# Two taps at a time in column tiles for batch 1, and a new order of work in the kernel's opening

## The edit

- Batch 1's main channels are loaded into four half tiles: for each half of 64 channels, rows 0 to 63 hold them with the halo, rows 64 to 127 the same one token later. TensorE mixes two taps in one matmul of 128 rows and 64 columns; four such steps for each half write the two column tiles of `mixed_pe`. The coefficient tiles (`pair_diag`) are 128x64, eight of them, built by ScalarE from two stacked identities. Four small matmuls spread the taps for them.
- Two more warm-up matmuls stand ahead of this mixing.
- The two sums of exponentials are computed together on GpSimd, with one reciprocal for both, right behind batch 0's last tap.
- On VectorE `x_lo` of batch 0 comes one tap of the remaining channels earlier and the low weights of pieces 0 and 1 come behind it; on ScalarE the high weights of pieces 2 to 4 come behind both `x_hi`.
- `first_pair` runs the remaining channels pass by pass over both tiles instead of tile by tile, and batch 0's low weights last.
- Loads of `xraw_rem` and of the weights' remaining channels are one transfer where they were two.

```diff
+        built = shared[:].rearrange("p b t -> p (b t)")
+        stacked = built[:, 0:REM]
+        pair_diag = built[:, REM:9 * REM].rearrange("p (k n c) -> p k n c", n=2, c=REM)
+        two_taps = [g[n][:].rearrange("p b t -> p (b t)")[:, 0:HALO + T] for n in range(2)]
+        spread_pair = acc[:, 0, 0:16].rearrange("p (n k) -> p n k", n=2)
...
# loads (SyncE)
-                for t in range(B):
-                    sp.dma_start(xraw[:, t, HALO:], x[0:P, t, 0:T]).then_inc(x_first_loaded[t], 16)
-                for t in range(B):
-                    sp.dma_start(xraw_rem[t * REM:(t + 1) * REM, HALO:], x[P:D, t, 0:T]).then_inc(x_rem_first_loaded, 16)
+                sp.dma_start(xraw[:, 0, HALO:], x[0:P, 0, 0:T]).then_inc(x_first_loaded[0], 16)
+                sp.dma_start(xraw_rem[:, HALO:], x[P:D, :, 0:T].rearrange("c t n -> t c n")).then_inc(x_rem_first_loaded, 16)
+                for n in range(2):
+                    for later in range(2):
+                        sp.dma_start(two_taps[n][later * REM:(later + 1) * REM, HALO - later:],
+                                     x[n * REM:(n + 1) * REM, 1, 0:T + later]).then_inc(x_first_loaded[1], 16)
...
# ScalarE
-            act.wait_ge(taps_step, 3)
-            act.wait_ge(ident_step, 2)
-            for k in range(TAPS):
-                if k == 2:
-                    act.wait_ge(rem_taps_spread, 1)
-                    nc.scalar.activation(taps[:, 1, 0:TAPS], spread_rem, ACT.Copy).then_inc(rem_taps_ready, 1)
-                nc.scalar.activation(diag[:, k, :], ident, ACT.Copy, scale=taps[:, 0, k:k + 1]).then_inc(diag_done, 1)
+            act.wait_ge(pair_taps_spread, 1)
+            nc.scalar.activation(pair_taps[:, :, 0:TAPS], spread_pair[:, :, 0:TAPS], ACT.Copy).then_inc(pair_taps_ready, 1)
+            act.wait_ge(rem_taps_spread, 1)
+            nc.scalar.activation(taps[:, 1, 0:TAPS], spread_rem, ACT.Copy).then_inc(rem_taps_ready, 1)
+            act.wait_ge(pair_taps_ready, 1)
+            act.wait_ge(ident_step, 3)
+            for k in range(4):
+                for n in range(2):
+                    nc.scalar.activation(pair_diag[:, k, n, :], stacked, ACT.Copy,
+                                         scale=pair_taps[:, n, 2 * k:2 * k + 1]).then_inc(diag_done, 1)
...
-            for n in range(4):
+            for n in range(2):
                 weights_hi(0, n)
             act.wait_ge(first_mix, TAPS)
             act.wait_ge(sums_ready, 1)
             nc.scalar.activation(X2[0][:, 0, :], mixed[:, 0, :], ACT.Copy,
                                  scale=taps[:, 0, TAPS:TAPS + 1]).then_inc(x_hi_done[0], 1)
-            weights_hi(0, 4)
-            weights_hi(0, 5)
             act.wait_ge(mixed_pe_done, 1)
             nc.scalar.activation(X2[0][:, 1, :], mixed_pe, ACT.Copy,
                                  scale=taps[:, 0, TAPS:TAPS + 1]).then_inc(mixed_pe_hi, 1)
+            for n in range(2, 5):
+                weights_hi(0, n)
             act.wait_ge(first_rem_mix, TAPS - 1)
-            act.wait_ge(sums_ready, 2)
             nc.scalar.activation(X2[2][:, 0, :], mixed_rem[:], ACT.Copy,
                                  scale=taps[:, 1, TAPS:TAPS + 1]).then_inc(x_rem_hi_done[0], 1)
+            weights_hi(0, 5)
             weights_hi(0, 6)
...
# VectorE
             for k in range(4, TAPS):
                 mix_first(k)
+                if k == TAPS - 1:
+                    dve.wait_ge(sum_step, 5)
+                    nc.vector.reciprocal(taps[:, :, TAPS], tsum[:]).then_inc(sums_ready, 1)
                 mix_first_rem(k - 3)
-            dve.wait_ge(sum_step, 5)
-            nc.vector.reciprocal(taps[:, 0, TAPS:TAPS + 1], tsum[:, 0:1]).then_inc(sums_ready, 1)
-            weights_lo(0, 0)
             mix_first_rem(4)
-            weights_lo(0, 1)
-            mix_first_rem(5)
-            dve.wait_ge(sum_step, 10)
-            nc.vector.reciprocal(taps[:, 1, TAPS:TAPS + 1], tsum[:, 1:2]).then_inc(sums_ready, 1)
             dve.wait_ge(x_hi_done[0], 1)
             nc.vector.scalar_tensor_tensor(X2[1][:, 0, :], ...).then_inc(x_lo_done[0], 1)
+            weights_lo(0, 0)
+            mix_first_rem(5)
             mix_first_rem(6)
             dve.wait_ge(mixed_pe_hi, 1)
             nc.vector.scalar_tensor_tensor(X2[1][:, 1, :], ...).then_inc(mixed_pe_lo, 1)
+            weights_lo(0, 1)
...
# TensorE, mixing
+            warm_up(2 * P)
+            warm_up(2 * P)
+            pe.wait_ge(x_first_loaded[1], 64)
+            pe.wait_ge(pair_halo_cleared, 4)
+            for k in range(4):
+                for n in range(2):
+                    pe.wait_ge(diag_done, 2 * k + n + 1)
+                    last = nc.tensor.matmul(mixed_pe[n * REM:(n + 1) * REM], pair_diag[:, k, n, :],
+                                            two_taps[n][:, 2 * k:2 * k + T], start=(k == 0), stop=(k == 3))
...
# TensorE, first_pair
+                for t, (hi_ready_0, lo_ready_0) in enumerate(((x_hi_done[0], x_lo_done[0]), (mixed_pe_hi, mixed_pe_lo))):
+                    up = [(up_hi, hi, hi_ready_0, 1), (up_hi, lo, lo_ready_0, 1), (up_lo, hi, w1_lo_done, lo_count(0))]
+                    if t == 1:
+                        up = [up[0], up[2], up[1]]
+                    for n, (w, v, done, count) in enumerate(up):
+                        pe.wait_ge(done, count)
+                        for j in range(2):
+                            last = nc.tensor.matmul(first_h[j][:, t, :], w[0][:, cols[j]], v[:, t, :],
+                                                    start=(n == 0), stop=False)
+                last.then_inc(first_pass, 1)
+                pe.wait_ge(first_pass, 1)
+                for n, (w, part, done, count) in enumerate(((up_rem_hi, 0, x_rem_hi_done[0], 1),
+                                                            (up_rem_lo, 0, w1_lo_done, lo_count(1)),
+                                                            (up_rem_hi, 1, x_rem_lo_done[0], 1))):
+                    pe.wait_ge(done, count)
+                    for j in range(2):
                         for t, rows in enumerate(HALVES):
                             last = nc.tensor.matmul(first_h[j][:, t, :], w[0][rows, cols[j]], rem[rows, part, :],
                                                     start=False, stop=(n == 2))
-                    last.then_inc(h_ready, 1)
+                        if n == 2:
+                            last.then_inc(h_ready, 1)
```

More of the change, by code:

```diff
@@ L56, in sem @@
             return ctx.enter_context(nc.semaphore(name))
-        head_taps = sb("head_taps", [HEADS, TAPS])
+        head_taps = sb("head_taps", [HEADS, TAPS + 1])
         tmax = sb("tmax", [HEADS, 1])
         tsum = sb("tsum", [P, 2])
-        three = sb("three", [P, 3])
+        three = sb("three", [P, 2, 3])
         head_of = sb("head_of", [HEADS, P + 2 * REM])
         taps = sb("taps", [P, 2, 8])
+        pair_taps = sb("pair_taps", [P, 2, 8])
         per_row = sb("per_row", [P, 3])
@@ L68, in build @@
         xraw_rem = sb("xraw_rem", [P, HALO + T])
-        spare = sb("spare", [P, 144])
+        spare = sb("spare", [P, 120])
         up_hi = [sb(f"up_hi{n}", [P, FF], F32R) for n in (1, 2)]
@@ L105, in build @@
         acc_rem = ps("acc_rem", [P, B, T])
-        diag = shared[:].rearrange("p b t -> p (b t)")[:, 0:TAPS * P].rearrange("p (k c) -> p k c", c=P)
-        ident = shared[:].rearrange("p b t -> p (b t)")[:, TAPS * P:(TAPS + 1) * P]
+        built = shared[:].rearrange("p b t -> p (b t)")
+        stacked = built[:, 0:REM]
+        pair_diag = built[:, REM:9 * REM].rearrange("p (k n c) -> p k n c", n=2, c=REM)
+        two_taps = [g[n][:].rearrange("p b t -> p (b t)")[:, 0:HALO + T] for n in range(2)]
         mixed_pe = h[1][:, 1, :]
@@ L128, in build @@
         diag_done = sem("diag_done")
+        pair_taps_spread = sem("pair_taps_spread")
+        pair_taps_ready = sem("pair_taps_ready")
+        pair_halo_cleared = sem("pair_halo_cleared")
+        last_tap_cleared = sem("last_tap_cleared")
         mixed_pe_done = sem("mixed_pe_done")
@@ L229, in piece_source @@
             if kind == "up_rem":
-                return [(w_in[P:D, a:b], slice(0, REM)), (w_in[P:D, a:b], slice(REM, P))]
+                return [(w_in[P:D, a:b].unsqueeze(0).to_broadcast([2, REM, b - a]), slice(0, P))]
             return [(w_out[a * P:b * P, :].rearrange("(c p) d -> p c d", p=P), slice(0, P))]
@@ L279, in load_x @@
                 sp.dma_start(xraw[:], src[0:P]).then_inc(x_loaded, 16)
-                for t in range(B):
-                    sp.dma_start(xraw_rem[t * REM:(t + 1) * REM, :], src[P:D, t, :]).then_inc(x_loaded, 16)
+                sp.dma_start(xraw_rem[:], src[P:D].rearrange("c t n -> t c n")).then_inc(x_loaded, 16)
             def load_w(layer, n):
@@ L342, in _ @@
         def _(pool):
+            nc.gpsimd.memset(head_taps[:, TAPS:], 0.0).then_inc(last_tap_cleared, 1)
             nc.gpsimd.memset(head_of[:], 1.0).then_inc(head_of_step, 1)
@@ L354, in _ @@
```

(60 more changed lines are left out.)

## The computation

```python
# x: (2, 4096, 192), weight: (8, 7); 24 channels share a head's taps
w = np.exp(weight - max); w = w / (sum(w) + 1e-9)
out[b, s, h, g] = sum_k w[h, k] * x_pad[b, s + k, h, g]        # 6 zeros ahead of the sequence
x = out.reshape(8192, 192)
h = x @ moe_w_in                                                # 192 -> 2048
g = where(h >= 1, h, where(h <= -1, 0, (h + 1)**2 / 4))
x = g @ moe_w_out                                               # 2048 -> 192
h = x @ moe2_w_in
g = s * max(h, 0)**2 + b
return g @ moe2_w_out
```

## Baseline

| | us |
|---|---|
| median of three runs | 1122.0 |
| the profiled execution's own time | 1122.05 |
| its span in the profile | 1119.9 |
| TensorE busy | 1114.1 (99%) |
| VectorE busy | 855.1 (76%) |
| ScalarE busy | 691.9 (62%) |
| GpSimd busy | 12.7 (1%) |

### Profiler output for the unedited kernel

The page is one execution under the profiler, slowest core; times in us unless marked ns, Lnnn a source line. Parts: engine busy times, 40 slices in busy tenths (PEclk is TensorE's granted clock), DMA queues, the critical chain, the costliest instruction groups (busy, mean ns, idle before and its releaser), DMA issues.

```text
span 1119.9 us, 22859 instructions
## 1 busy us (share of the span) xinstructions
PE 1114.1 (99%) x9718; PEld 916.0 (82%) x9718; DVE 855.1 (76%) x773; ACT 691.9 (62%) x691; POOL 12.7 (1%) x29
## 2 busy tenths in 40 slices
PE   9999999999999999999999999999999999999998
PEld 6888888888888888888888888888888888888887
DVE  8999878776787778867778777787767877766655
ACT  7878755576655665566654666556656566665554
POOL 4000000000000000000000000000000000000000
PEclk9999999999999999999999999999999999999999
DMA  5022100100000000010000100001000000000000
GB/s 168 22 67 67 30 1 1 30 30 1 1 1 30 29 1 1 1 34 25 1 1 2 57 1 1 1 27 32 1 1 1 1 29 1 1 1 1 29 1 29
DMA packets 13044, 21.30 MB, mean 19 GB/s; under 512 B 1184, under 2 KB 5792, under 8 KB 12960
## 3 DMA queue, kind: packets, MB, share of 16 engines
q1 hardware_dynamic: 12880, 19.99, 5.9%
q0 software_dynamic: 64, 0.00, 0.0%
q10 hardware_dynamic: 16, 0.00, 0.0%
HBM read 13.70 MB, written 6.29 MB: 18 GB/s over the span
## 4 chain that ended last, share of the span: by engine, by line
PE 99%; DVE 1%; ACT 0%; issue 0%; ACTq 0%
PE h L913 31%; PE acc L1006 31%; PE acc_rem L1017 20%; PE h L926 15%; DVE mixed L725 0%; DVE mixed_rem L735 0%; PE acc L1035 0%; PE acc_rem L1038 0%; ACT L538 0%; PE acc L960 0%; PE acc L1096 0%; PE acc_rem L1096 0%; DVE x_lo L836 0%; PE h L1143 0%; ACTq L536 0%
## 5 line engine op out<-in xcount | busy, mean ns | idle before, releaser
L633 DVE SCALAR_TENSOR_TENSOR g<-r,per_row,h 128x1024 f32<-128x1024 f32 x128 | 161.9, 1278 | 94.2 <-ACT r L416 94.2
L439 ACT ACTIVATE g_hi<-g,per_row 128x1024 fp32r<-128x1024 f32 x127 | 146.4, 1153 | 114.3 <-PE acc_rem L1017 105.0
L413 ACT ACTIVATE r<-h,per_row 128x1024 f32<-128x1024 f32 x126 | 136.1, 1113 | 113.5 <-PE h L926 113.1
L416 ACT ACTIVATE r<-h 128x1024 f32<-128x1024 f32 x128 | 127.4, 1025 | 127.0 <-PE h L926 123.5
L913 PE MATMUL h<-x_rem,up_rem_hi 64*128 64x512 f32 x1016 | 197.8, 386 | 0.0
L1006 PE MATMUL acc<-g_lo,dn_hi 64*128 64x512 f32 x1012 | 197.0, 386 | 0.0
L1006 PE MATMUL acc<-g_hi,dn_hi 64*128 64x512 f32 x1012 | 197.0, 386 | 0.0
L1006 PE MATMUL acc<-g_hi,dn_lo 64*128 64x512 f32 x1012 | 197.0, 386 | 0.0
L1017 PE MATMUL acc_rem<-g_hi,dn_rem 64*128 64x512 f32 x1012 | 197.0, 386 | 0.0
L1017 PE MATMUL acc_rem<-g_lo,dn_rem 64*128 64x512 f32 x1012 | 197.0, 386 | 0.0
L657 DVE SCALAR_TENSOR_TENSOR g_lo<-g,per_row,g_hi 128x1024 fp32r<-128x1024 f32 x127 | 162.7, 1281 | 35.0 <-ACT g_hi L439 34.9
(11 more groups left out here) (184 smaller groups left out, 1377.4 us busy)
## 6 DMA issues: line engine op xcount, KB each, us to landing
xraw<-in_x SPq DMA_DIRECT2D x7, 518.0 KB, 4.3
out<-res SPq DMA_DIRECT2D x7, 512.0 KB, 3.2
stage<-in_moe_w_out SPq DMA_DIRECT2D x6, 384.0 KB, 3.4
xraw_rem<-in_x SPq DMA_DIRECT2D x14, 129.5 KB, 4.0
out<-shared SPq DMA_DIRECT2D x7, 256.0 KB, 3.4
stage<-in_moe_w_in SPq DMA_DIRECT2D x6, 256.0 KB, 4.7
stage<-in_moe_w_in SPq DMA_DIRECT2D x2, 512.0 KB, 5.1
xraw<-in_x SPq DMA_DIRECT2D x2, 256.0 KB, 2.8
```

The lines of the kernel that those rows point to most:

```text
L413: nc.scalar.activation(r[k][:], h[k][:], ACT.Relu, scale=0.5, bias=half[:, 0:1]).then_inc(r_ready if two else relu_done[k], 1)
L416: nc.scalar.activation(r[k][:], h[k][:], ACT.Relu).then_inc(r_ready, 1)
L439: nc.scalar.activation(dst[:], g[k][:], ACT.Identity, bias=shift[:, 0:1]).then_inc(hi_ready, 1)
L633: nc.vector.scalar_tensor_tensor(g[k][:], r[k][:], scale[:, 0:1], h[k][:], ALU.mult, ALU.mult).then_inc(h_used, 1)
```

## Measured

Run time went up by 1.7%.

The changed kernel takes 1141.74 us (median of five runs, 1139.48 to 1142.61) against 1122.02 before: 1.0172 times as long, with a 95% interval of 1.0161 to 1.0184. The span grew from 1119.9 to 1140.8 us. The forecast was 1122.1 us, with 1120.8 to 1123.4 as the range.

What follows compares the result with a forecast made beforehand. TensorE runs almost without a gap from 14 us, with VectorE the limit before that; only the run's start and new gaps count. 1122.0 - 0.2 saved + 0.3 of new wait = 1122.1 us, range 1120.8 to 1123.4.

Steps and rivals of the forecast that it cites:

- mixed_rem's first tap: Opening, ScalarE: the tap ends near 8.1 us instead of 6.73, behind two tap copies and eight narrow coefficient copies.
- TensorE's mixing is not on the path, and ends 1 to 1.5 us earlier: Opening, TensorE: half as many column-tile passes end the mixing earlier than 12.14 us, which releases nothing that is late.
- The rest of the sum: Opening to g_hi: the estimates for copies, VectorE's wait, the reciprocal and g_hi, giving 0.2 us saved against 0.3 lost.
- The narrow copies: ScalarE, opening: eight narrow coefficient copies and two tap copies at 0.25 us each, 2.0 us, begun near 5.3 us.
- 0.6 us of wait: VectorE, opening: it wants mixed_rem's first tap at 7.46 us and waits some 0.6 us for it.
- The reciprocal's gain: VectorE, opening: the reciprocal ahead of one mixing step starts x_hi about 0.66 us earlier.
- the two cancel: Opening: the reciprocal's 0.66 us and VectorE's 0.6 us wait cancel, so x_hi starts near 11.0 us as before.
- g_hi came 0.2 us late: Behind the first pair: both tiles end together in pass-by-pass order, so TensorE waits about 0.3 us more for g_hi.
- The way to 1120.9 us: Strongest way to the faster side: x_rem's first tap comes in time, both gains are kept, and the time is 1120.9 us.
- its own two terms: Gains in the 1120.9 us case: 0.66 us from the reciprocal and the 0.6 us wait for x_lo.

## Afterwards

### Why the prediction was wrong

The main cause, stated outright: the change rewrote the loads of the 64 remaining channels as single transfers whose outermost dimension has two entries, and such a transfer ran alone at 51 GB/s with a DMA share of 0.13, two engines' worth of 16. With those loads split again and everything else kept, the kernel took 1123.6 us instead of 1141.7, so they are 18.1 of the 19.7 us. In the kernel before, the same merging alone cost 14.0 us (1136.0); the other 4 us arise only together with the rest of the change, and how is open.

- **The step that failed first: a term for the loads that the sum did not have.** The prediction let mixed_rem's first tap end near 8.1 us, limited by ScalarE's copies alone. It ended at 12.08 (11.36 + 0.72), for its 256 KB had not landed (with this load split the tap started at 6.76). The sum had terms for ScalarE, VectorE and TensorE and put the transfers at nothing without a reason; the diff listed the merged loads. The trace before showed that they were tight: a 512 KB load took 4.1 us to land, the DMA share was 0.91 from 8 to 10 us, and ScalarE already waited 1.13 us for an `up_rem` piece. No row of it showed what the order of the dimensions does. In the opening the merged load took longer than the estimated 5 us that 256 KB would need at 51 GB/s (issued at 1.32; the tap that waits for it started at 11.36), beside other loads; how they share the engines is not shown.
- **Why it is the order of the dimensions.** The same merged loads with the 64 channels outermost took 1123.4 us. With four groups outermost the DMA share in such a load rose from 0.13 to 0.26, the rate from 51 to 98 GB/s, and the time fell to 1129.7 us. The Trainium skill, "DMA: Bandwidth & Descriptors", section "Why a DMA increments its semaphore by 16 and not by 1", states that rule: the number of engines is the largest, up to 16, that divides the outermost dimensions of both sides, and "Rules for kernel authors" there names a leading broadcast of few copies as the case to avoid. The traces agree at 2 and 4 by share and rate; at 64 the time agrees, and 512 KB landed in 4.0 us.
- **How 10 us of load become TensorE time.** Measured against the kernel with split loads, the second pair of tiles starts 5.6 us later (23.9 against 18.3): the opening's late data. The first use of g_hi comes 9.8 us later (32.5 against 22.7): ScalarE, served in order, stood 4.4 us before a weight piece with the activation behind it. The next block of passes is 12.0 us later (39.86 against 27.82): behind the wait TensorE ran with a granted clock of 0.50 up to 37.9 us. In the second block the same repeats: two weight pieces hold ScalarE for 9.4 us, TensorE idles 3.9 us and then shows a granted clock of 0.50; that is the last 7.4 of the 19.4 us between the two spans. The two stops thus cost 13.8 us, of which TensorE stood idle for 8.3; the rest, about 5.5 us, is almost all matmuls at the lower clock.
- **The transfers that cost nothing.** With only the later blocks' loads of x left merged, the kernel took 1124.0 us, as with none merged (1123.6). They ran at 51 GB/s too, but nothing waits for them.
- **"TensorE's mixing is not on the path, and ends 1 to 1.5 us earlier": wrong by itself.** Even with split loads it ended at 13.7 us instead of 12.14. Its data, now four transfers of 128 KB, lie there only at 8.3 us, and the first steps, behind an idle stretch of 1.6 us, ran at half speed (0.85 us each) until the trace's first clock record at 11.98 us, then at 0.43; in the kernel before that record stands at 7.36 us. The matmuls of the first pair stand behind the mixing in one queue, so it got on the path. Four warm-ups in place of two, filling the idle stretch, cut the mixing from 5.45 to 3.65 us and the time to 1122.3 us.
- **The rest of the sum held in total, partly by luck.** The narrow copies took 2.02 us for eight (forecast 2.0) but began at 4.86 us, not 5.3, so with split loads VectorE hardly waited for the first tap (it began at 7.57; forecast, 0.6 us of wait). The reciprocal's gain was real: x_hi started at 10.48 us instead of 11.02, where the forecast had the two cancel. VectorE's later steps absorbed it; with split loads and four warm-ups batch 1's x_lo started at 14.19 us, as before (14.21), the first pair still ended near 17.3 us, and g_hi came 0.2 us late (forecast about 0.3). That kernel took 1122.3 us, and with split loads and the old mixing by seven full-width matmuls 1122.7, beside a forecast of 1122.1: the new order of work neither gains nor loses what can be measured. The way to 1120.9 us is answered too: its condition, the first tap in time, was met there, and the 1.26 us that it promised did not come. (By its own two terms it should read 1120.7.)

### What to carry to other kernels

Before merging transfers, read the outermost dimension of the new access pattern: with two copies outermost the loads ran at 51 GB/s, and the same bytes with 64 channels outermost cost no more than split loads. When a time is predicted, every changed load gets a term of its own; in a profile, a DMA share near 2/16 beside waiting engines is the sign to look for. And where engines serve their queues in order, one late load stops all that stands behind it: here a weight piece not needed for microseconds stopped the activation that TensorE wanted next.

### What the runs showed of the hardware that was not expected

- Slow loads also made a later load's issue slow: behind the merged loads SyncE needed 3.76 us for an issue that took 0.59 before, and 0.60 where only the order of the dimensions was turned.
- With split loads TensorE ran its first 3.7 us of mixing at half speed. The windows read a granted clock of 1.00 there only because the trace has no clock record ahead of 11.98 us; the distances of the weight loads (0.85, then 0.43 us) show the speed. The same holds for the opening of every kernel here, up to 7.36 us in the kernel before. After idle stretches of 4 us later on, the granted clock read 0.50.
- An fp32 subtraction on GpSimd lengthened VectorE's fp32 taps from 0.75 to 1.22 us, though the two touched different tiles. The Trainium skill, "SBUF — State Buffer", section "SBUF: two separate sides", describes a port pair that the two engines share and that the op which starts first holds to its end, also where VectorE's op has two inputs in SBUF and GpSimd's reads SBUF. This trace agrees in the lengthening (0.47 us beside a GpSimd op of 1.05 us that had started 0.38 us earlier); what is held, and for how long, it does not show.
